# Products of the first expert layers, for experts 1 to 3, built from seven half-size ones a pair

**Profiler page.** One profiled execution on the slowest core, in us unless ns is written; L12 is line 12 of the kernel. 1 busy time (PEld: TensorE's weight loads), 2 busy tenths in 40 slices (PEclk: granted clock), 3 DMA queues, 4 the chain that ended last, 5 costly groups with the idle time before them and its releaser, 6 DMA issues.

```text
span 898.9 us, 12972 instructions
## 1 busy us (share of the span) xinstructions
PE 890.7 (99%) x4440; PEld 766.5 (85%) x4440; DVE 377.5 (42%) x735; ACT 287.1 (32%) x590; POOL 371.1 (41%) x366
## 2 busy tenths in 40 slices
PE   8999999999999999999999999999999999999998
PEld 6999999999888888888888888888888888888886
DVE  7888889889312121212021221212121212855563
ACT  6888889889311111101010101010111111322222
POOL 7378754564462057502066401167220388411110
PEclk9999999999999999999999999999999999999999
DMA  6776667752340002200012100022100022000001
GB/s 195 182 210 194 163 177 201 194 146 65 92 188 0 0 23 93 70 0 0 0 47 93 47 0 0 0 69 73 45 0 0 0 70 71 12 23 18 18 24 47
DMA packets 25163, 64.05 MB, mean 71 GB/s; under 512 B 5441, under 2 KB 7617, under 8 KB 25001
## 3 DMA queue, kind: packets, MB, share of 16 engines
q1 hardware_dynamic: 23064, 58.53, 22.6%
q10 hardware_dynamic: 2064, 5.11, 2.3%
HBM read 36.80 MB, written 3.31 MB: 45 GB/s over the span
## 4 chain that ended last, share of the span: by engine, by line
PE 97%; DVE 1%; DMA 0%; ACT 0%; issue 0%; SPq 0%; DVEq 0%
PE bank L1094 10%; PE bank L1095 10%; PE bank L1108 10%; PE bank L1096 10%; PE bank L1107 10%; PE bank L1109 10%; PE bank L1047 8%; PE bank L1024 7%; PE bank L1035 7%; PE bank L1129 2%; PE bank L1127 2%; PE bank L1161 2%; PE bank L1128 2%; PE bank L1160 2%; PE bank L1159 2%; PE bank L1008 2%
## 5 line engine op out<-in xcount | busy, mean ns | idle before, releaser
L901 DVE SCALAR_TENSOR_TENSOR g_lo<-bank,g_hi 128x512 fp32r<-128x512 f32 x96 | 66.4, 692 | 344.3 <-ACT g_hi L733 344.3
L733 ACT ACTIVATE g_hi<-bank 128x512 fp32r<-128x512 f32 x96 | 57.5, 598 | 456.9 <-PE bank L1096 456.9
L562 POOL TENSOR_TENSOR y_acc<-y_acc,y_part 128x512 f32<-128x512 f32 x48 | 60.9, 1305 | 268.7 <-DVE y_part L907 268.7
L839 DVE TENSOR_TENSOR pt_lo<-bank,pt_hi 128x384 fp32r<-128x384 f32 x192 | 97.3, 549 | 2.4 <-ACT pt_hi L666 2.4
L832 DVE TENSOR_SCALAR_CACHE_REDUCE masked<-bank 128x768 f32<-128x768 f32 x96 | 91.7, 956 | 14.2 <-PE bank L1024 7.5
L657 ACT ACTIVATE prob<-masked,row_min 128x768 f32<-128x768 f32 x96 | 90.1, 939 | 9.0 <-issue 5.3
L666 ACT ACTIVATE pt_hi<-bank 128x384 fp32r<-128x384 f32 x192 | 84.1, 491 | 26.8 <-PE bank L1035 26.8
L1035 PE MATMUL bank<-ident,prob 128*128 128x128 f32 x576 | 79.0, 272 | 0.4 <-DVE pt_lo L839 0.2
L1094 PE MATMUL bank<-x_hi,wa_hi 128*128 x192 | 74.8, 390 | 0.0
L1096 PE MATMUL bank<-x_hi,wa_lo 128*128 x192 | 74.7, 389 | 0.0
L1107 PE MATMUL bank<-g_hi,wa_hi 128*128 128x512 f32 x192 | 74.7, 389 | 0.0
(11 more groups left out here) (148 smaller groups left out, 1688.7 us busy)
## 6 DMA issues: line engine op xcount, KB each, us to landing
w_raw<-weights_in SPq DMA_DIRECT2D x40, 512.0 KB, 3.4
q_hihi<-q_hi SPq DMA_DIRECT2D x30, 192.0 KB, 4.0
k_raw<-k_t SPq DMA_DIRECT2D x8, 384.0 KB, 4.8
v_raw<-v_in SPq DMA_DIRECT2D x8, 384.0 KB, 5.0
rec_wide<-rec_rows SPq DMA_DIRECT2D x16, 192.0 KB, 3.4
p_all<-p_rows SPq DMA_DIRECT2D x1, 3072.0 KB, 10.7
out<-o_buf SPq DMA_DIRECT2D x12, 256.0 KB, 2.0
k_himask<-k_hi SPq DMA_DIRECT2D x15, 192.0 KB, 4.2
```

The lines of the kernel that those rows point to most:

```text
L839: dve.tensor_tensor(pt_lo[:, m % PT, :], turned(m), f32(pt_hi[:, m % PT, :]), ALU.subtract).then_inc(pt_lo_done, 1)
```

**Starting point.**

| what | value |
|---|---|
| time, median of 3 runs (lowest, highest) | 901.64 us (901.09, 901.64) |
| the profiled execution's own time, its span | 901.05 us, 898.9 us |
| PE busy | 890.7 us, 99% |
| DVE, ACT, POOL busy | 42%, 32%, 41% |
| PE's share of the chain that ended last | 97% |
| granted TensorE clock | 1.00 |
| DMA engines busy from a half of the span on | at most 0.2 in a slice |
| a weight piece (512 KB), issue to landing | 3.4 us median |

**Task.**

```python
x = attn_out.transpose(0, 2, 1, 3).reshape(1536, 512)
p = domain_probs / (domain_probs.sum(-1, keepdims=True) + 1e-09)
for e in range(4):
    h = np.maximum(x @ w1[e], 0.0)        # 1536x512 @ 512x1024
    out += p[:, e:e + 1] * (h @ w2[e])    # 1536x1024 @ 1024x512
h = out @ w_in                            # 512x1024
e = np.exp(h - h.max(-1, keepdims=True))
solu = h * e / (e.sum(-1, keepdims=True) + 1e-9)
ln = (solu - solu.mean(-1, keepdims=True)) / np.sqrt(solu.var(-1, keepdims=True) + 1e-6) * g_ln
return ln @ w_out
```

**Patch.** A pair p of hidden blocks f = 2p, 2p + 1 is now computed for experts 1 to 3 as one 2 by 2 block product: rows of w1 split by block, the 512 inputs split in two halves of 256, the 512 tokens in two halves of 256. Seven block products on sums and differences take the place of eight; each (`product`) is 6 matmuls of 256 columns. The sums of x are made once by VectorE in expert 0 and kept in DRAM, and each chunk's seven x operands come back to one of two slots in SBUF, 3.67 MB a chunk. The sums of the weights are made by GpSimd between `up_piece` and `down_piece`. The seven products are gathered in PSUM and in SBUF by copies of ScalarE and additions of VectorE. The second layer's `down(f)` stands inside the next pair. The loops over experts and chunks are written out, expert 0 keeps its old products, the ring of g has 2 places in place of 4, and the probabilities are loaded a chunk at a time.

```diff
+HC = TC // 2
+YR = 4
+GR = 2
+FORM = 4 * HC
+FORMS = 7
+XC = 2 * DB * TC
+XSPLIT = FORMS * FORM
...
@@ -423,12 +492,29 @@
             sp.wait_ge(x_split, PAIRS + NC - 1)
             sp.wait_ge(pv_done, KB * STEPS)
             sp.wait_ge(p_out, 32)
-            rows = p_rows[0:E_N * TT, :].rearrange("c t -> (c t)")
-            sp.dma_start(p_all[:], rows.partition_broadcast(P)).then_inc(p_loaded, 16)
-            with sp.Fori(FB // 2, (E_N + 1) * FB // 2) as j:
-                for r in range(2):
-                    piece_load(2 * j + r, r)
+            sp.dma_start(p_now[:], p_row(0)).then_inc(p_loaded, 16)
+            for piece in (FB, FB + 1):
+                piece_load(piece, piece % 2)
+            for c in range(NC):
+                for form, (k, half) in enumerate(((0, 0), (1, 0), (1, 1))):
+                    for part in range(2):
+                        blocks = x_all[:, c * XC + part * DB * TC:c * XC + (part + 1) * DB * TC].rearrange("p (d t) -> p d t", d=DB)
+                        source = blocks[:, 2 * k:2 * k + 2, half * HC:(half + 1) * HC]
+                        first = form * FORM + part * TC
+                        target = x_rows[c, :, first:first + TC].rearrange("p (d t) -> p d t", d=2)
+                        sp.dma_start(target, f32(source)).then_inc(forms_out[c], 16)
+            for batch in range(2 * NC):
+                c, dd = batch // 2, batch % 2
+                sp.wait_ge(x_step, X_FORM * (batch + 1))
+                source = (s_hi, s_lo)[batch % 2][:].rearrange("p a b c -> p (a b c)")[:, 0:8 * HC].rearrange("p (a t) -> p a t", t=HC)
+                target = x_rows[c, :, 3 * FORM:].rearrange("p (a d t) -> p a d t", d=2, t=HC)[:, :, dd, :]
+                sp.dma_start(target, f32(source)).then_inc(stage_out[batch % 2], 16)
+            for piece in range(FB + 2, (E_N + 1) * FB):
+                e, f = (piece - 2) // FB, (piece - 2) % FB
+                if 1 <= e < E_N:
+                    sp.wait_ge(w_step, w_forms_of(e, f // 2) + W_FORM)
+                piece_load(piece, piece % 2)
 
             with sp.Fori(0, TT // 2) as j:
                 for r in range(2):
...
+            def w_forms(e, p):
+                base = w_forms_of(e, p)
+                a11, a12, a21, a22 = (w_raw[r][:, k * HC:(k + 1) * HC] for r in range(2) for k in range(2))
+                s1 = [w_block(w, 2 * p + 1, 0) for w in (w_hi, w_lo)]
+                s2, s3, s4 = ([s[:, p, form, :] for s in (s_hi, s_lo)] for form in range(3))
+                a, b, d = form_a[:], form_b[:], form_c[:]
+                def split(form, sums, step):
+                    gp.wait_ge(w_step, base + step)
+                    gp.tensor_scalar(form[0], sums, 1.0, 1.0, ALU.mult, ALU.mult).then_inc(w_step, 1)
+                    gp.wait_ge(w_step, base + step + 1)
+                    gp.tensor_tensor(form[1], sums, f32(form[0]), ALU.subtract).then_inc(w_step, 1)
+                if e == 1:
+                    for r in range(2):
+                        gp.wait_ge(stage_out[r], 16 * NC)
+                if base:
+                    gp.wait_ge(w_step, base)
+                gp.tensor_tensor(a, a21, a22, ALU.add).then_inc(w_step, 1)
+                split(s1, a, 1)
+                gp.tensor_tensor(b, a, a11, ALU.subtract).then_inc(w_step, 1)
+                split(s2, b, 4)
+                gp.tensor_tensor(d, a11, a21, ALU.subtract).then_inc(w_step, 1)
+                split(s3, d, 7)
+                gp.tensor_tensor(a, a12, b, ALU.subtract).then_inc(w_step, 1)
+                split(s4, a, 10)
+            def next_pieces(e, scaled):
+                for p in range(FB // 2):
+                    for f in (2 * p, 2 * p + 1):
+                        up_piece(e, f)
+                    if not scaled:
+                        w_forms(e + 1, p)
+                    if scaled and p == FB // 2 - 1:
+                        add_y(e, 1)
+                    for f in (2 * p, 2 * p + 1):
+                        down_piece(e, f, scaled)
...
-            with gp.Fori(0, E_N - 1) as e:
-                expert(e, False)
-            expert(E_N - 1, True)
+            for e in range(E_N - 1):
+                add_y(e, 0)
+                add_y(e, 1)
+                next_pieces(e, False)
+                add_y(e, 2)
+            add_y(E_N - 1, 0)
+            first_x2()
+            next_pieces(E_N - 1, True)
...
+            def load_p(n):
+                if n >= 1:
+                    act.wait_ge(y_scaled, 4 + DB * n)
+                    act.dma_start(p_now[:], p_row(n)).then_inc(p_loaded, 16)
+            def load_forms(use):
+                if use >= (E_N - 1) * NC:
+                    return
+                if use < 2:
+                    act.wait_ge(h_full, FB * (use + 2))
+                else:
+                    act.wait_ge(form_full, EVENTS * (FB // 2) * (use - 1))
+                act.wait_ge(forms_out[use % NC], 16 * 6)
+                for r in range(2):
+                    act.wait_ge(stage_out[r], 16 * (use % NC + 1))
+                split, base = (FORMS - 2) * FORM, use % 2 * XSPLIT
+                rest = form_tail[:] if use % 2 else x_all[:, split:XSPLIT]
+                act.dma_start(f32(x_all[:, base:base + split]), x_rows[use % NC, :, 0:split]).then_inc(slot_in[use % 2], 16)
+                act.dma_start(f32(rest), x_rows[use % NC, :, split:]).then_inc(slot_in[use % 2], 16)
+            def hidden_hi(n):
                 for f in range(FB):
                     act.wait_ge(h_full, FB * n + f + 1)
-                    act.wait_ge(g_used, FB * n + f + 1)
-                    act.activation(g_hi[:, f % 4, :], bank[:, f % 4, :], ACT.Relu).then_inc(g_hi_done, 1)
+                    act.wait_ge(g_used, 4 + FB * n + f - GR + 1)
+                    act.activation(g_hi[:, f % GR, :], bank[:, f % 4, :], ACT.Relu).then_inc(g_hi_done, 1)
+                    if f == 3:
+                        load_p(n)
+                    if n == NC - 1 and f == 0:
+                        load_forms(0)
+            def pair_hi(n, q, p):
+                even, odd = 2 * p, 2 * p + 1
+                act.wait_ge(form_full, EVENTS * q + 1)
+                act.wait_ge(c11_done, q + 1)
+                act.activation(u1[:], bank[:, p % 2, 0:HC], ACT.Copy).then_inc(u1_done, 1)
+                act.wait_ge(form_full, EVENTS * q + 3)
+                act.wait_ge(c12_done, 1 + q)
+                act.activation(u2[:], bank[:, p % 2, 0:HC], ACT.Copy).then_inc(u2_done, 1)
+                act.wait_ge(g_lo_done, FB * n + even + 4)
+                act.activation(c_odd[:], bank[:, 3, 0:HC], ACT.Copy).then_inc(w5_done, 1)
+                if p == (2 if n % NC == 0 else 0):
+                    load_forms(n - NC + 1)
+                act.wait_ge(c12_done, 1 + q + 1)
+                act.activation(g_hi[:, even % GR, :], c_even[:], ACT.Relu).then_inc(g_hi_done, 1)
+                act.wait_ge(c22_done, q + 1)
+                act.wait_ge(g_used, 4 + FB * n + odd - GR + 1)
+                act.activation(g_hi[:, odd % GR, HC:TC], c_odd[:], ACT.Relu)
+                act.wait_ge(form_full, EVENTS * q + 6)
+                act.activation(g_hi[:, odd % GR, 0:HC], bank[:, p % 2, 0:HC], ACT.Relu).then_inc(g_hi_done, 1)
+            for c in range(NC):
+                hidden_hi(c)
+            for e in range(1, E_N):
+                for c in range(NC):
+                    for p in range(FB // 2):
+                        pair_hi(NC * e + c, pair_of(e, c, p), p)
+                        if p == 1:
+                            load_p(NC * e + c)
...
+            def scale_y(n, d):
+                dve.wait_ge(g_used, 4 + FB * n + FB)
+                dve.wait_ge(p_loaded, 16 * (n + 1))
+                dve.wait_ge(y_added, DB * n + d + 1)
+                dve.tensor_tensor(y_part_of(n, d), bank[:, Y0 + d, :], p_now[:],
+                                  ALU.mult).then_inc(y_scaled, 1)
...
+            def pair_lo(n, q, p):
+                even, odd = 2 * p, 2 * p + 1
+                first = p == 0
+                dve.wait_ge(form_full, EVENTS * q + 2)
+                dve.wait_ge(u1_done, q + 1)
+                dve.wait_ge(g_lo_done, FB * n + even + 3)
+                dve.tensor_tensor(c_even[:, 0:HC], bank[:, 2, 0:HC], u1[:], ALU.add).then_inc(c11_done, 1)
+                dve.wait_ge(form_full, EVENTS * q + 4)
+                dve.wait_ge(w5_done, q + 1)
+                dve.tensor_tensor(c_odd[:], bank[:, p % 2, 0:HC], c_odd[:], ALU.add).then_inc(c22_done, 1)
+                if first:
+                    scale_y(n - 1, 0)
+                dve.wait_ge(form_full, EVENTS * q + 5)
+                dve.wait_ge(u2_done, q + 1)
+                dve.wait_ge(c11_done, q + 2)
+                dve.tensor_tensor(c_even[:, HC:TC], bank[:, 3, 0:HC], u2[:], ALU.add).then_inc(c12_done, 1)
+                if first:
+                    scale_y(n - 1, 1)
+                dve.wait_ge(g_hi_done, FB * n + even + 1)
```

(189 more changed lines are left out.)

83 lines of the change are left out of this document (66 added, 17 removed).

**After the run.** Run time went up by 1.3%.

| | time, median (lowest to highest) | span |
|---|---|---|
| before | 901.64 us (901.09 to 901.65) | 898.9 us |
| after | 913.34 us (913.30 to 914.23) | 911.5 us |

The ratio is 1.0134, 95% interval 1.0116 to 1.0151: slower by 11.7 us, outside the predicted range and on the other side.

A forecast was written before the change was run, and what follows sets the result against it. TensorE was taken to bound the expert stage, busy 99% of the span. 901.6 - 16 (products) + 2 (last expert's waiting) + 1 (small waits) = 889 us, range 881 to 900, chance of faster 0.81.

The forecast's parts named there:

- the gain of the products: Per pair, 24 matmuls of 512 columns (5.44 us) become 42 of 256 (5.0 us): about 0.44 us gained, 16 us over 36 pairs.
- the gathers are free: ScalarE and VectorE work lies mostly beside the path; every gathered bank has a product or down block of time before needed.
- the fourth pair's sums end a few us before the next expert reads them: At expert changes, GpSimd's sums, starting after y's additions, were to be ready a few us before needed.
- The weight sums were put at 6.5 us a pair: GpSimd, per pair: 4 half-width sums, 4 roundings and 4 subtractions, 6.5 us together.
- 15.5 was summed: GpSimd's time per pair: up splits, weight sums, down splits and waiting, some 15.5 us against 10.4 of TensorE.
- their usual 2 us of waiting: GpSimd's wait for the next weight piece, about 2 us per pair.
- the way to slower: GpSimd sums, slowed by x loads, 5 us late at three expert changes, gathers 0.2 us a pair: 911 us; slower 0.15.
- The waiting in the last expert: Scaled splits and additions of y (5.2 us) come before the next block's x is split: 2 us of waiting.

**Why the prediction of a gain was wrong.**

**Main cause.** The new products gained 13 us, and work beside TensorE that came too late cost more than that. GpSimd, which makes the weight splits and the new weight sums, takes 17.2 to 18.0 us a pair where TensorE takes 10.5, so the last pair's weight piece is loaded just when the next x slot (3.67 MB) is. In the fourth pair of the first chunk of experts 2 and 3 that piece took 10.5 and 11.7 us instead of about 4, TensorE waited 5.5 and 7.1 us and came back at half its clock; the two chunks took 49.94 and 51.89 us instead of 42.08, 17.7 us in all. With the x load issued one pair earlier and nothing else changed the kernel took 900.93 us, not 913.34; with the load left in place and nearly stripped of its traffic 900.19; with the load in place and GpSimd's weight sums cut to 16 columns 894.31.

**What held: the gain of the products.** The prediction said that matmuls of 256 columns cost more than half of one of 512, 0.119 us against 0.2265, so that 36 pairs gain 16 us and not the 24.5 that the columns suggest. Measured: a chunk of four pairs takes 42.08 us against 43.52, 1.44 us less, 13.0 over nine chunks. From 42.08 = 96 x 0.2265 + 168 x t, t is 0.121 us; that 2 ns over 42 matmuls and 36 pairs is the 3 us. With every late arrival removed (x load earlier, additions and sums cut) the kernel took 891.23 us, a ratio of 0.9883; that is 13.0 us of gain less a wait of 1.4 us in expert 0 and about 1 us not accounted for.

**What held: the gathers are free.** No wait of TensorE for u1, u2, c_even or c_odd is in the list of the kernel after.

**The step that failed: "the fourth pair's sums end a few us before the next expert reads them", said of GpSimd's weight sums.** Two terms of GpSimd's time a pair were wrong. The weight sums were put at 6.5 us a pair, half of the 1.29 and 0.62 us that full-width operations had taken; at half the width they took 0.74 and 0.41 us, and 8.6 us a pair with the gaps. Even at 16 columns one takes 0.22 us. That makes 17.2 us and more for the pair where 15.5 was summed; over three pairs that moves the last one by 5 to 7 us. At 15.5 us a pair the last piece would have been asked for at about 504 us (an estimate: 510.58 less three times 2.1), 5 us or more before the x load instead of 0.7 us behind it. The other term was missing from the sum: the loads of the next pieces were priced at their usual 2 us of waiting, with the x load beside them only in the sentence on the way to slower. That sentence named the right mechanism (GpSimd, slowed by the x loads, 5 us late at the expert changes, 911 us), but held it to be unlikely, though both issue times could have been put on one axis: the x load is issued 2.34 pairs into the chunk (509.85 us, the chunk having begun at 485.2), the last piece 2.41 pairs into it. That its 911 us lies near the 913.34 measured is in part luck: it had three late changes of 5 us where there were two of 7.9 and 9.8, and 7 us for gathers that cost nothing. With nearly no x traffic GpSimd's own share is 2.5 us at each of the two changes.

The trace of the kernel before already had a weight piece slowed by a large load:

```profile
p_all<-p_rows SPq DMA_DIRECT2D x1, 3072.0 KB, 10.7
```

A weight piece issued at 253.24 us, 4.1 us behind this 3 MB load on the same queue, took 7.9 us there, not the 3.4 of the median; TensorE had no use for it yet and did not wait.

**The waiting in the last expert, put at 2 us, was too small.** The additions of y stood between the last up and down splits (5.05 us) and held back the next block's third x tile. TensorE waited 3.3 us and restarted at half its clock. With these additions cut to 16 columns the kernel took 907.09 us, 6.3 us less; by the traces 5.2 us of this lie in the last expert, and the rest is a difference at the expert changes, before the edited additions run.

**The cost of a wait.** All of this was priced at the length of the wait. The 5.5 us wait cost 7.86, the 7.1 us wait 9.81, the 3.3 us wait 5.2 with a shorter one of 0.4 beside it. Behind the first: the granted clock from 520 to 524 us was 0.51, which is the 1.2 GHz level, and 0.64 in the 4 us behind, and 19 matmuls of 256 columns there started 0.213 us apart instead of 0.12 (1.8 us). The Trainium skill, page "TensorE: Matmul & The Clock Gate", section "Wait — 56ns, not 53.3ns?", says that start to start is the columns divided by 1.2 GHz while the array is cold, and by 2.4 GHz plus about 2.5 ns once it is warm. The trace agrees for the cold one (256 columns: 213 ns, measured 213) and not for the warm one: 109 ns by the rule, 121 measured, and 216 against 226.5 at 512 columns; these matmuls each load new weights, which may be the difference, but no run here separates that.

**The sum.** 901.6 - 13.0 (nine chunks) + 17.7 (two expert changes) + 5.2 (last expert) + 1.3 (a wait of TensorE for g_lo in expert 0, where VectorE makes the x sums) gives 912.8 us, measured 913.34.

**What to carry to other kernels.**

- When work moves to a helper engine, its time per step has to be compared with the bounding engine's new, shorter step, and its narrow operations are not priced by the share of the width: here halves cost 57% and 65% of wholes. A helper that needs 17 us a step against 10.5 lives on its lead: with 32.1 us of it the first expert change lost nothing, with 26.4 us the two behind it lost 2.5 us each even with next to no x traffic.
- Put bulk prefetches and the small loads that someone waits for on one time axis. The 3.67 MB load landed more than 10 us before its chunk began, while the 0.5 MB piece had no time to spare; moving the large one by one pair was worth 12.8 us.
- A wait of 3 to 7 us of TensorE costs about 2 to 3 us more than its length here, since it comes back at half its clock. Shorter ones can do so too: with the x load earlier and the additions cut, waits of 0.6 and 1.2 us close together were followed by a clock of 0.62 over 4 us, while with the x load earlier alone a single wait of 1.5 us left it at 1.00.

**What the runs showed of the hardware that was not expected.**

- A 512 KB load issued 0.7 us after a 3.67 MB load on another queue landed after 10.5 us, about when the DMA engines fell idle again; with the large one issued 9 us before it, a piece took 4.9 us. The Trainium skill, page "DMA: Bandwidth & Descriptors", section "Queues, rings and completion order", says that each DMA engine goes round its queues packet by packet. If that gave the small load an even share of the 400 GB/s seen here, it would need 2.6 us of traffic, and with the 3 us or so that any piece takes at least, under 6 us (an estimate); the trace shows 10.5, and no run tells whether packet sizes explain it.
- Half-width GpSimd operations: 740 ns at 256 columns against 1290 at 512 for two inputs, 407 against 620 for one, 220 and 200 to 210 at 16 columns.
- The wait of 1.3 us of TensorE for g_lo in expert 0 appeared in four of the seven profiles of kernels with this change (1.2 to 1.4 us) and not in the other three, in which nothing that acts before expert 1 differs. What decides it was not found.
- The kernel with the earlier x load spread from 898.33 to 903.83 us over ten executions, and the kernel before from 900.83 to 902.66 over nineteen.
